# First tile of linear attention: order of the output products, filler matmuls, GpSimd's residuals and the load of v

### Which function is being tuned?

```python
for t in range(S):
    state = alpha[:, :, t, :, None] * state + np.einsum('bhd,bhe->bhde', k[:, :, t], v[:, :, t])
    y[:, :, t] = np.einsum('bhd,bhde->bhe', q[:, :, t], state)
x = attn_out.transpose(0, 2, 1, 3).reshape(B * S, H * D)
h = x @ w_in1;  x = (h - np.tanh(h)) @ w_out1
h = x @ w_in2;  x = (np.maximum(h, 0) + alpha2 * np.minimum(h, 0)) @ w_out2
```

### Which lines change?

In the first tile, both outputs of lane 0 now stand ahead of group 8 of lane 1. The first low parts on VectorE become an entry of their own, `x_low`, behind that group's copies. The three fp32 filler matmuls behind the last output are gone. In their place there are two fillers of 512 columns ahead of lane 0's group 8, one behind lane 1's group 8 and one behind the last output. The small fillers at the very start are four rather than two.

GpSimd now waits for VectorE's first w_lo before it makes its own three. From tile 1 on, SyncE issues the load of v only after group 3 of that tile has been scored. For tile 5, group 1 moves from slot 2 to slot 3.

```diff
--- before.py
+++ after.py
@@ -45,7 +45,7 @@
 
 
 E_SLOTS = {1: (3, 7, 13, 16, 19, 21, 24), 2: (3, 7, 12, 15, 18, 20, 22), 3: (3, 7, 12, 15, 18, 20, 22),
-           4: (3, 7, 12, 15, 18, 20, 22), 5: (2, 7, 12, 15, 17, 20, 22)}
+           4: (3, 7, 12, 15, 18, 20, 22), 5: (3, 7, 12, 15, 17, 20, 22)}
 
 ST_SLOTS = (2, 1, 1, 1, 1)
 Y_AT = 27
@@ -84,13 +84,17 @@
 
 
 BEFORE = [[("level", 0, level)] + [("level", 1, level - 1)] * (level > 1) for level in range(1, LEVELS + 1)]
-BEFORE += [[("Y", 0, 0), ("level", 1, LEVELS)], [("Y", 0, 1)], [("Y", 1, 0), ("Y", 1, 1), ("busy", 0, 0)]]
+BEFORE += [[("Y", 0, 0), ("Y", 0, 1), ("level", 1, LEVELS)], [("x_low", 0, 0), ("x_low", 0, 1)],
+           [("Y", 1, 0), ("Y", 1, 1)]]
+
+BEFORE[LEVELS - 1].insert(0, ("busy", 6, 2))
+BEFORE[LEVELS].append(("busy", 8, 1))
+BEFORE[LEVELS + 2].append(("busy", 8, 1))
 BEFORE[1].append(("clear", 0, 0))
 BEFORE[2].append(("clear", 1, 0))
 BEFORE[LEVELS - 2].insert(0, ("place", 0, 0))
-BUSY = 3
-
-FILLING = 2
+
+FILLING = 4
 
 LEFT_OVER = [[[] for _ in range(HALF_SLOTS)] for _ in range(TILES)]
 LEFT_OVER[0][0] = [("KT", b) for b in range(B)]
@@ -464,6 +468,8 @@
                 else:
                     sp.wait_ge(ld_kT, MOVES * 16 * n)
                 sp.dma_start(odd, a_odd[bass.ds(a * 128, 128), :]).then_inc(ld_odd, 16)
+
+                sp.wait_ge(scored[LANES], SCORED * n + 3)
                 load_v(a)
 
             def load_weights(which, f):
@@ -642,15 +648,17 @@
 
             def first_y(lane, i):
 
-                pe.wait_ge(prob_cleared[lane], 3)
-                pe.wait_ge(ld_v, 16)
-                pe.wait_ge(placed[lane], PLACED if lane == 0 else PLACED // 2)
-                if lane == 0:
-                    pe.wait_ge(copied[lane], FAR_COPIES)
-                else:
+                if i == 0:
+                    pe.wait_ge(prob_cleared[lane], 3)
+                    pe.wait_ge(placed[lane], PLACED if lane == 0 else PLACED // 2)
+                if (lane, i) == (0, 0):
+                    pe.wait_ge(ld_v, 16)
+                    pe.wait_ge(copied[0], FAR_COPIES)
+                if (lane, i) == (1, 0):
                     pe.wait_ge(placed_vector, PLACED // 2)
-
-                    pe.wait_ge(copied[lane], 4 + 2 * (i + 1))
+                if lane == 1:
+
+                    pe.wait_ge(copied[1], 4 + 2 * (i + 1))
                     pe.wait_ge(copied_vector, 2 * (i + 1))
                 y_batch(lane_y[lane][i], DUO * lane + i, False)
 
@@ -717,10 +725,16 @@
                                            start=True, stop=True)
                 mm.then_inc(st_done, 1)
 
-            def busy():
-
-                for _ in range(BUSY):
-                    pe.matmul(acc[:, 1, 0:128], ident[:, :], ident[:, :], start=True, stop=True)
+            def busy(e, count):
+
+
+                if e == 6:
+                    pe.wait_ge(w_hi_made, 1)
+                    pe.wait_ge(masked[1], 5)
+                else:
+                    pe.wait_ge(copied[1], 4)
+                for _ in range(count):
+                    pe.matmul(acc[:, 1, :], w_hi[:, 0, 0:128], w_hi[:, 0, 0:512], start=True, stop=True)
 
             def first_tile(work):
                 for what, lane, l in work:
@@ -729,7 +743,7 @@
                     if what == "Y":
                         first_y(lane, l)
                     if what == "busy":
-                        busy()
+                        busy(lane, l)
 
             def attention(work, a):
                 for what, i in work:
@@ -1094,11 +1108,11 @@
                             for odd in range(2):
                                 to, frm = far_8(lane, 1, odd, b)
                                 dve.tensor_copy(to, frm).then_inc(copied_vector, 1)
-                    if what == "Y" and (lane, l) == (0, 1):
-
-                        weights([0])
-                        x_low(0)
-                        x_low(1)
+                    if what == "x_low":
+
+                        if l == 0:
+                            weights([0])
+                        x_low(l)
                     if what == "Y" and lane == 1:
                         x_low(DUO + l)
                         if l == 1:
@@ -1423,6 +1437,8 @@
             pool.drain().then_inc(const, 1)
             for work in BEFORE:
                 first_tile(work)
+
+            pool.wait_ge(w_lo_made, 1)
             for f in W_LO_GPSIMD:
                 w_low(0, f)
             for a in range(1, TILES):
```

### What did one profiled run look like?

The page is one execution under the profiler, slowest core; times in us unless marked ns, Lnnn a source line. Parts: engine busy times, 40 slices in busy tenths (PEclk is TensorE's granted clock), DMA queues, the critical chain, the costliest instruction groups (busy, mean ns, idle before and its releaser), DMA issues.

```text
span 930.3 us, 22777 instructions
## 1 busy us (share of the span) xinstructions
PE 903.0 (97%) x9914; PEld 743.6 (80%) x9914; DVE 565.6 (61%) x723; ACT 327.1 (35%) x536; POOL 210.2 (23%) x193
## 2 busy tenths in 40 slices
PE   3699999999999999999999999999999999999998
PEld 3688788888888888788888888888888888888886
DVE  7888848656774676487344555555555555555553
ACT  6852633254344325433445521211211211212211
POOL 7634505332350434044214420000000000000000
PEclk9999999999999999999999999999999999999999
DMA  8560072036005402610072020010100100100000
GB/s 283 145 234 2 2 207 91 3 76 221 3 3 136 161 2 59 200 41 3 2 244 96 0 70 0 22 46 0 68 0 0 68 0 0 68 0 0 35 1 34
DMA packets 24965, 61.05 MB, mean 66 GB/s; under 512 B 3216, under 2 KB 11408, under 8 KB 22352
## 3 DMA queue, kind: packets, MB, share of 16 engines
q1 hardware_dynamic: 24880, 59.79, 20.5%
HBM read 46.15 MB, written 9.44 MB: 60 GB/s over the span
## 4 chain that ended last, share of the span: by engine, by line
PE 95%; issue 1%; POOL 1%; DMA 1%; ACT 0%; DVE 0%; POOLq 0%
PE ph L766 43%; PE acc L775 14%; PE acc L776 14%; PE acc L777 14%; PE ps L554 4%; PE ps L637 1%; POOL k_t L1308 1%; PE py L637 1%; PE ps L541 1%; PE ps L548 1%; PE ph L637 1%; DMA q_early<-q 1%; PE py L714 0%; POOL k_t L1301 0%; PE ps L714 0%
## 5 line engine op out<-in xcount | busy, mean ns | idle before, releaser
L978 ACT ACTIVATE g_hi<-g 128x512 fp32r<-128x512 f32 x192 | 121.2, 631 | 423.8 <-PE acc L777 333.6
L1229 DVE TENSOR_TENSOR g_lo<-g,g_hi 128x512 fp32r<-128x512 f32 x192 | 142.0, 740 | 195.3 <-ACT g_hi L978 194.7
L775 PE MATMUL acc<-g_lo,w_hi 128*128 128x512 f32 x576 | 226.6, 393 | 0.0
L777 PE MATMUL acc<-g_hi,w_hi 128*128 128x512 f32 x576 | 224.3, 389 | 0.0
L776 PE MATMUL acc<-g_hi,w_lo 128*128 128x512 f32 x576 | 224.2, 389 | 0.0
L766 PE MATMUL ph<-x_hi,w_lo 128*128 128x512 f32 x576 | 165.3, 395 | 0.5 <-DVE w_lo L1204 0.5
L766 PE MATMUL ph<-x_hi,w_hi 128*128 128x512 f32 x576 | 162.1, 390 | 0.0
L766 PE MATMUL ph<-x_lo,w_hi 128*128 128x512 f32 x576 | 162.0, 389 | 0.0
L775 PEld LDWEIGHTS acc<-g_lo,w_hi 128*128 128x128 f32 x576 | 108.1, 188 | 23.6 <-DVE g_lo L1229 0.6
L766 PEld LDWEIGHTS ph<-x_lo,w_hi 128*128 128x128 f32 x576 | 108.1, 188 | 23.1 <-DVE x_lo L1084 0.5
L766 PEld LDWEIGHTS ph<-x_hi,w_hi 128*128 128x128 f32 x576 | 108.1, 188 | 22.9
(11 more groups left out here) (151 smaller groups left out, 620.9 us busy)
## 6 DMA issues: line engine op xcount, KB each, us to landing
v_t<-v SPq DMA_DIRECT2D x6, 1024.0 KB, 7.2
a_t<-alpha SPq DMA_DIRECT2D x5, 1024.0 KB, 7.2
k_t<-k SPq DMA_DIRECT2D x5, 1024.0 KB, 5.0
x<-x_out SPq DMA_DIRECT2D x6, 768.0 KB, 8.8
x_in<-x SPq DMA_DIRECT2D x6, 768.0 KB, 4.9
kT<-trees SPq DMA_DIRECT2D x64, 64.0 KB, 2.0
q_w<-q SPq DMA_DIRECT2D x10, 384.0 KB, 5.6
out<-prob SPq DMA_DIRECT2D x5, 768.0 KB, 3.8
```

The source lines that it names most:

```text
L775: pe.matmul(acc[:, m, :], w_hi[:, f, part], g_lo[:, f % 2, :], start=(f == 0), stop=False)
L777: mm = pe.matmul(acc[:, m, :], w_hi[:, f, part], g_hi[:, f % 2, :], start=False, stop=(f == NF - 1))
L978: act.activation(g_hi[:, f % 2, :], g[:, f % 2, :], ACT.Copy).then_inc(g_hi_made, 1)
L1229: dve.tensor_tensor(g_lo[:, f % 2, :], g[:, f % 2, :], g_hi[:, f % 2, :].bitcast(F32), ALU.subtract).then_inc(g_lo_made, 1)
```

### What were the times without the change?

| what | value |
|---|---|
| median of 3 runs | 931.83 us (931.3 to 932.65) |
| profiled execution, its own time | 932.04 us |
| span of its trace | 930.3 us |
| PE busy | 903.0 us, 97% of the span |
| DVE busy | 565.6 us, 61% |
| ACT busy | 327.1 us, 35% |
| POOL busy | 210.2 us, 23% |
| PE busy in 0 to 40 us of the span | 1.50, 5.83, 3.72 and 7.21 us in the four stretches of 10 us |
| granted TensorE clock | 1.00 in every stretch |

### What did the forecast say?

TensorE, 97% busy, was taken to bound the kernel, leaving only idle time or slow matmuls in the first 47 us and a few later stalls. 931.8 - 1.2 (join) - 1.2 (tile 5) = 929.4 us, range 927.6 to 931.8.

### Did it help?

The edit hardly moved the run time (-0.24%).

| | before | after |
|---|---|---|
| median | 931.27 us (12 runs) | 928.45 us (12 runs) |
| lowest, highest | 929.75, 932.65 us | 927.34, 931.08 us |
| profiled execution, its own time | 932.04 us | 927.36 us |
| span of its trace | 930.3 us | 925.7 us |

The ratio is 0.9976, with a 95% interval of 0.9966 to 0.9986: 2.2 us faster by the ratio (1.3 to 3.2 us), 2.8 us by the medians. A second measurement of the same kernel gave 0.9972 (0.9962 to 0.9983). The two traces differ by more, 4.6 us: that of before comes from an execution above its median, that of after from one of the fastest. What the traces show must therefore be weighed against the medians.

The account below looks back on a forecast made before the run.

Parts of the forecast that it names:

- The stop in tile 5: Group 1 of tile 5, TensorE stopped 1.45 us mid-matmuls: v loaded later and a slot later save 1.2 us, with some doubt.
- VectorE's low part: End of first tile: with GpSimd held back, VectorE reaches the last x_lo 1.46 us earlier; TensorE must follow.
- 0.9 us for the output: Lane 0's first output, first tile: fillers ahead of group 8 keep TensorE at work, so it could take 0.9 us less.
- 0.5 us for the copies: First tile: lane 1's copies no longer overlap an output of lane 0, costing some 0.5 us.
- the join: Where attention meets the first MLP block, end of first tile: 1.2 us saved, between 0.3 and 1.7.
- the later parts: v loaded later and group 1 of tile 5 one slot later: together 1.2 us saved at that group's stop.

### Why was the prediction right?

The prediction was 929.4 us in a range of 927.6 to 931.8, faster than before. The kernel took 928.45 us, at a ratio to the kernel before of 0.9976 (0.9966 to 0.9986).

**The main cause.** By the middle values, about two thirds of the gain come from TensorE stops with no releaser in the tiles beside the MLP, and about one third from the end of the first tile. With only v late and group 1 of tile 5 in slot 3, the kernel gained 1.5 us (0.6 to 2.3 us by its ratio). With only the first tile's changes it gained 0.7 us (ratio 0.9992, whose interval of 0.9981 to 1.0002 just includes no change). The sum, 2.2 us, is that of the whole change. The first part is clear of noise; the second, and so the shares, are not.

**The stop in tile 5: the place was right, the reason half right.** The prediction took 1.2 us of the 1.45 us stop in the middle of group 1, and gave v's late load and the later slot as its cure without telling them apart. The runs do. All four traces with group 1 in slot 2 have the stop, 2.26 us even with v late, and none of ten traces with slot 3 has it. With v early in slot 3 there was 0.92 us of waiting in the MLP matmuls behind; with both changes that too was gone, and stops of up to 0.53 us stood in a later group in three of nine traces. So the slot cures the group; that the late v cures what follows rests on one trace.

The matmuls of a group have no waits between them, so nothing in the program stops TensorE there. The stops are a lack of instructions: in all four traces the stop ended 1.33 to 1.52 us after a packet of 16384 bytes of the profile's `instruction` queue had landed, and in the kernel after that packet was there 1.70 us before the group. Data transfers can hold such packets up. With weight slices 7 to 12 loaded later, DMA share 0.02 instead of 1.02, a packet landed at 24.27 instead of 26.89 us and a stop of 1.70 us inside a group of the first tile vanished, while one of 0.54 us came up where the transfers now were. What else sets the start of a packet stays open.

**VectorE's low part: the size was right, its worth depends on TensorE's own chain.** The prediction read 1.46 us off the w_lo that took 2.41 us beside GpSimd and 0.95 us alone. It took 0.96 us after. But TensorE has to get there too. GpSimd's wait alone, added to the kernel before, shortened the stretch from the first output to the second MLP block by only 0.34 us (11.30 to 10.96 us), with a first output at half clock (1.93 us) and a stop of 0.48 us inside a later one. Taking the wait out of the kernel after cost 0.94 us, at full clock. The prediction's own terms for TensorE's chain, 0.9 us for the output less 0.5 us for the copies, come to 0.4 us; its 1.2 us for the join is more than they allow, and was not worked out.

**The faster first output: a chance, not a certainty.** The prediction had the fillers save 0.9 us on the first output. In two traces of the changed kernel it took 1.08 us rather than 1.93, which is that. But in five of ten traces with the fillers it still took 1.94 us. With such outputs and the new order the stretch from the first output to the second MLP block was 11.5 to 11.8 us, longer than the 11.30 us of the kernel before; with fast ones it was 9.96 us. So the join's term, 1.2 us in the prediction, is 0.7 us (-0.2 to 1.8 us) in the measured times, between two outcomes that lie 1.9 us apart. The fillers make the fast one likelier. A mean granted clock of 0.992 or 0.993, the value of the traces with the early rise, stands in 11 of 20 executions of the changed kernel and in none of 11 without the fillers ahead of group 8. Those 11 took 928.20 us in the median, and four at 0.987 took 930.15 us. By the medians of all executions the kernel without these fillers was 0.9 us slower (929.39 us), with overlapping intervals.

**The reordering cost what was feared, or less.** The prediction charged 0.5 us for lane 1's copies, which no longer hide behind an output. In the trace of the changed kernel TensorE waits 0.46 us for them ahead of lane 1's first output, behind a filler of 0.50 us. With the old order put back the stretch was 11.47 instead of 11.84 us at half clock, 0.37 us. At full clock and with two more fillers it was 9.82 instead of 9.96 us. The kernel with the old order took 927.63 us (ratio 0.9966, 0.9954 to 0.9978), so no gain of the new order is to be seen.

**The sum came out partly by luck.** By the middle values the join was put 0.5 us too high (1.2 against 0.7 us) and the later parts 0.3 us too low (1.2 against 1.5 us); the intervals of both parts hold 1.2 us, so neither error is shown. The prediction treated the join as one number, where single executions fall into two groups nearly 2 us apart, and gave v's load no term of its own. It may be worth about as much as the slot: each beside the first tile's changes brought the ratio from 0.9992 to 0.9982, with overlapping intervals.

**Best version seen.** With the old order and two more fillers of 512 columns ahead of the first output the kernel took 927.85 us (ratio 0.9961, 0.9948 to 0.9975), the lowest ratio. It beats the kernel before. Against the kernel after, 928.60 us on the same chip, and the old order alone, 927.63 us on another, the intervals overlap.

### What carries over to other kernels?

When an engine stops in the middle of a group whose instructions wait for nothing, look at how densely its instructions come, at when the last packet of the `instruction` queue landed, and at what the DMA engines carry in those microseconds. Put slow instructions ahead of the dense group, and large transfers behind it; then look again, since the stop may move with the transfers.

A faster operation off TensorE is worth only what TensorE's own chain leaves open: read both chains up to their meeting point, at both clock levels. And where one trace differs from the next by 2 us for the same code, let the medians, not the pair of traces, say what a part is worth, and look whether the mean clock of each execution splits them into groups.

### What was not expected of the hardware?

- The clock level at the first output differed between traces of the same filler sequence: 1.08 us or 1.94 us for the same 32 matmuls, with a granted clock of 0.88 or 0.50 in the mean of 35 to 40 us. The clock rose at 35.9 to 37.7 us or at 38.9 us and later.
- A clock of 1.00 in the profile does not always mean full speed: two traces show it from 35 to 40 us beside an output of 1.93 or 1.94 us, since their first clock event, the rise, comes only at 42.63 and 38.91 us.
- TensorE can run out of instructions in the middle of a group: it went on 1.33 to 1.52 us after a packet of 16384 bytes of the `instruction` queue had landed, in five stops of 0.92 to 2.26 us.
- A stop of 2.26 us in the middle of a busy stretch was followed by a granted clock of 0.58 in the mean of the next 4 us, so that the stop cost more than its length. That was in one trace, of an execution of 934.88 us; behind a stop of 1.95 us in another the clock stayed at 1.00.
- GpSimd's three low parts, 2.1 us each beside VectorE's (6.32 us), did not get shorter by waiting: 6.99 us. Of VectorE's own, the first fell from 2.41 to 0.96 us and the next two from 3.66 to 3.46 us, but the one behind them took 2.01 instead of 0.95 us. TensorE waited for none of these before 106 us.
